# Slot sums of a soft mixture of experts as 64x32 TensorE tiles on unpadded weights

**Profile.** The page is one execution under the profiler, slowest core; times in us unless marked ns, Lnnn a source line. Parts: engine busy times, 40 slices in busy tenths (PEclk is TensorE's granted clock), DMA queues, the critical chain, the costliest instruction groups (busy, mean ns, idle before and its releaser), DMA issues.

```text
span 272.3 us, 7961 instructions
## 1 busy us (share of the span) xinstructions
PE 246.3 (90%) x3264; PEld 206.8 (76%) x3264; DVE 181.4 (67%) x458; ACT 112.9 (41%) x201; POOL 64.3 (24%) x98
## 2 busy tenths in 40 slices
PE   0459897989998999999899998999999999999995
PEld 0449886989897998988569626665767779999995
DVE  6981774879785978888558506347998866544550
ACT  4436336374837475652333005432900023444431
POOL 7422132232332335257501304320000000000000
PEclk9999998999999999999999999999999999999999
DMA  4961999999997756500999999970000001222222
GB/s 114 300 217 29 321 311 330 322 302 311 336 309 246 229 178 186 195 24 2 329 411 428 420 424 438 431 311 0 2 0 0 2 0 67 77 99 75 94 91 81
DMA packets 18595, 54.72 MB, mean 201 GB/s; under 512 B 3232, under 2 KB 10560, under 8 KB 17408
## 3 DMA queue, kind: packets, MB, share of 16 engines
q1 hardware_dynamic: 16400, 52.26, 53.8%
q10 hardware_dynamic: 2160, 1.97, 2.5%
HBM read 49.99 MB, written 4.23 MB: 199 GB/s over the span
## 4 chain that ended last, share of the span: by engine, by line
PE 58%; DVE 6%; ACT 1%; issue 1%; DVEq 0%
PE ps L1006 49%; PE ps L1222 4%; PE ps L1097 2%; DVE attn L772 1%; DVE xreg L798 1%; PE ps L1103 1%; PE ps L1228 1%; DVE attn L755 1%; DVE attn L785 1%; DVE attn L784 1%; ACT freg L632 1%; PE ps L1164 1%; PE ps L1235 0%; ACT freg L674 0%; PE ps L1155 0%
## 5 line engine op out<-in xcount | busy, mean ns | idle before, releaser
L1006 PE MATMUL ps<-attn 128*64 128x41 f32 (+3 forms) x2016 | 90.1, 250 | 6.1 <-DVE attn L772 2.2
L1006 PEld LDWEIGHTS ps<-attn 128*64 128x64 f32 (+1 forms) x2016 | 85.0, 138 | 12.7 <-issue 4.5
L510 POOL TENSOR_TENSOR attn<-attn 128x160 f32<-128x160 f32 x48 | 21.1, 462 | 73.0 <-issue 58.7
L580 ACT COPY attn<-attn 64x328 f32<-64x328 f32 x48 | 22.2, 463 | 29.6 <-DMA attn<-kk 14.9
L772 DVE SCALAR_TENSOR_TENSOR attn<-attn,small,ps 128x41 f32<-128x41 f32 x176 | 30.9, 247 | 4.4 <-PE ps L1006 4.4
L1006 PE MATMUL ps<-Whr,Phr 128*128 128x320 f32 x96 | 30.0, 313 | 0.0
L1006 PE MATMUL ps<-Whr,Plr 128*128 128x320 f32 x96 | 29.7, 309 | 0.0
L1006 PE MATMUL ps<-Wlr,Phr 128*128 128x320 f32 x96 | 29.6, 309 | 0.0
L1006 PE MATMUL ps<-woreg,tlow 128*128 128x320 f32 x96 | 26.3, 433 | 0.0
L1006 PEld LDWEIGHTS ps<-woreg,tlow 128*128 128x128 f32 x96 | 18.1, 190 | 7.8 <-issue 0.5
L755 DVE TENSOR_TENSOR attn<-ps,attn 128x512 f32<-128x512 f32 x24 | 16.5, 687 | 11.2 <-ACT attn L615 5.9
(11 more groups left out here) (165 smaller groups left out, 358.4 us busy)
## 6 DMA issues: line engine op xcount, KB each, us to landing
attn<-kk SPq DMA_DIRECT2D x24, 580.0 KB, 7.7
front<-w SPq DMA_DIRECT2D x10, 512.0 KB, 8.2
tail<-w SPq DMA_DIRECT2D x10, 512.0 KB, 8.4
xTreg<-w SPq DMA_DIRECT2D x4, 1280.0 KB, 14.0
xreg<-og SPq DMA_DIRECT2D x4, 960.0 KB, 9.2
xreg<-w SPq DMA_DIRECT2D x3, 1280.0 KB, 12.2
front<-wab SPq DMA_DIRECT2D x1, 3840.0 KB, 15.8
out<-tlow SPq DMA_DIRECT2D x24, 160.0 KB, 1.8
```

Source lines behind the costliest of these rows:

```text
L510: last = g.tensor_tensor(ksb[n % 2][:, c, 0:HU * D].rearrange("r (h e) -> r h e", h=HU), knb[n % 3][:, c], last_col[:, c].unsqueeze(2).to_ ...
L580: s.copy(vb[n % NV][rows, par, 0:VD], vdb[n % 3][rows]).then_inc(v_sb, 1)
L1006: return t_.matmul(o_, l_, r_, start=start, stop=stop)
```

**Starting point.**

- Median of three runs: 272.05 us
- Span of the profiled execution: 272.3 us
- TensorE busy: 246.3 us (90%), 3264 matmul records
- VectorE / ScalarE / GpSimd busy: 181.4 / 112.9 / 64.3 us
- Slot sums, TensorE: 96 records, 144.85 to 151.59 us
- Copies of the weights into `dz`: VectorE 3 x 690 ns, ScalarE 3 x 578 ns (medians)
- Zeros in `dz`, GpSimd: 2 x 1.38 us, from 132.0 us

**Task.**

```python
logits = x @ phi                          # 3072 x 32 slots
d = np.exp(logits - logits.max(0)); d /= d.sum(0) + 1e-09
slot_input = d.T @ x                      # 32 slots x 320 features, sums over all tokens
h = np.maximum(slot_input[e] @ w1[e], 0)  # each expert on its 4 slots
slot_out[e] = h @ w2[e]
c = softmax of the logits over the slots; out = (c @ slot_out), then a * b @ w_out
```

**Change tried.** The weights are stored once, as 32 columns on 128 partitions; the zeros and the GpSimd memsets are gone. Each piece (four chunks) is copied whole, by ScalarE, VectorE, ScalarE in turn. Each former matmul becomes two, of 64 rows and 32 columns: one for each head parity, into a bank of its own, and the four chunks of a piece go to the four groups of 32 partitions. ScalarE copies the second bank. The selection matrices are now the plain one (`C_SEL`) for both.

```diff
--- before.py
+++ after.py
@@ -212,12 +212,12 @@
         w2s = [w.rearrange("r (k n) -> r k n", k=8) for w in w2s + [front[:, 0:W2E]]]
         wabs = front[:, W2E:W2E + 5 * FF]
 
-        dz = dzreg[:, :].rearrange("r (c b n) -> r c b n", c=NC, b=B)
+        dz = dzreg[:, 0:NT * 64].rearrange("r (c b n) -> r c b n", c=NC, b=B)
         P4 = P4r[:, :].rearrange("r (t n) -> r t n", t=NT)
         hT = xTreg[:, 4 * W2E:4 * W2E + 1024].rearrange("r (k n) -> r k n", k=8)
         Lsb = freg[:, 0:S]
         dT = freg[:, S + 128:3 * S + 128].rearrange("r (c a t) -> r c a t", c=NC, a=2)
-        part = freg[:, 3 * S + 128:3 * S + 288]
+        part = freg[:, 3 * S + 128:3 * S + 448].rearrange("r (h n) -> r h n", h=2)
         Pt = [freg[:, i * 512:(i + 1) * 512].rearrange("r (k s) -> r k s", k=16) for i in range(4)]
         Pt += [xreg[:, i * 512:(i + 1) * 512].rearrange("r (k s) -> r k s", k=16) for i in range(4)]
         hsb = freg[:, 2048:3072]
@@ -284,7 +284,7 @@
 
         one = {n: sem(n) for n in (
             "logits_ps", "half_max", "logits_sb", "colmax_sb", "colmax_t", "maxrow_sb", "negmax_ps", "negmax_sb", "d_sb", "d_t",
-            "dz_zero", "p4_zero", "w4_zero", "dz_a", "dz_v", "ltok_ps", "lsub_sb", "e_tok", "ed_ready", "slot_ps", "part_sb", "seld_sb",
+            "p4_zero", "w4_zero", "dz_a", "dz_v", "ltok_ps", "lsub_sb", "e_tok", "ed_ready", "slot_ps", "part_sb", "seld_sb",
             "sT_ps", "sT_sb", "h_ps", "h_act", "h_dve", "hT_ps", "hT_act", "hT_dve", "o2_a", "ab_a", "p_ps", "pair_v", "pair_g",
             "q16", "q_sb", "q_ps", "q4_sb", "p_sb", "o2_ps", "o2_sb", "so_ps", "so_sb", "ab_ps", "ab_sb", "abT_ps",
             "abd_a", "abd_v", "z1_sb", "z2_sb", "z_sb", "z16_sb", "z16_sum", "w2_mm", "w_bank", "wh_sb", "wl_sb", "w4_ev", "w4_ps", "w4h_sb", "w4_sb", "ph_sb", "pl_sb",
@@ -533,13 +533,6 @@
                     last = g.tensor_tensor(x[:, p], x[:, p], d[:, 1, p].unsqueeze(2).to_broadcast([128, CB, D]), ALU.mult)
                 last.then_inc(last_sb, 1)
 
-            pool.wait_ge(y_ps, NB)
-            pool.wait_ge(x_ps, NB)
-            pool.wait_ge(t_sb, NB)
-            pool.wait_ge(x_sb, NU)
-            pool.wait_ge(last_sb, 2)
-            g.memset(dz[0:64, :, :, SLOTS:2 * SLOTS], 0.0)
-            g.memset(dz[64:128, :, :, 0:SLOTS], 0.0).then_inc(one["dz_zero"], 1)
             pool.wait_ge(one["ed_ready"], 1)
             for t in range(2, 18, 3):
                 pair_products(pool, g, t).then_inc(one["pair_g"], 1)
@@ -633,10 +626,11 @@
                              accum_out=dsum[a_]).then_inc(one["d_sb"], 1)
             act.wait_ge(one["lsub_sb"], 1)
             s.activation(Ed[:, :, 0:32], Ed[:, :, 0:32], ACT.Exp).then_inc(one["e_tok"], 1)
-            act.wait_ge(one["dz_zero"], 1)
-            for i in range(3):
+            for i in (0, 2):
                 act.wait_ge(one["d_t"], i + 1)
-                s.copy(dz[0:64, 4 * i:4 * i + 4, :, 0:SLOTS], dt_ps(i)[0:64]).then_inc(one["dz_a"], 1)
+                s.copy(dz[:, 4 * i:4 * i + 4], dt_ps(i)).then_inc(one["dz_a"], 1)
+            act.wait_ge(one["slot_ps"], 1)
+            s.copy(part[:, 1], ps[1][:, 0:160]).then_inc(one["part_sb"], 1)
 
             def relu():
                 act.wait_ge(one["h_ps"], 1)
@@ -876,10 +870,8 @@
             last.then_inc(one["lsub_sb"], 1)
             v_.wait_ge(one["d_sb"], 1)
             v.tensor_scalar(seld, cs[:, C_SEL:C_SEL + SLOTS], dsum[0], None, ALU.mult).then_inc(one["seld_sb"], 1)
-            v_.wait_ge(one["dz_zero"], 1)
-            for i in range(3):
-                v_.wait_ge(one["d_t"], i + 1)
-                v.tensor_copy(dz[64:128, 4 * i:4 * i + 4, :, SLOTS:2 * SLOTS], dt_ps(i)[64:128]).then_inc(one["dz_v"], 1)
+            v_.wait_ge(one["d_t"], 2)
+            v.tensor_copy(dz[:, 4:8], dt_ps(1)).then_inc(one["dz_v"], 1)
             v_.wait_ge(one["e_tok"], 1)
             v.tensor_copy(Ed[:, :, 32:64], Ed[:, :, 0:32]).then_inc(one["ed_ready"], 1)
             chain(v.reduce_sum(rsum, Ed[:, :, 0:32], AX_X))
@@ -896,7 +888,7 @@
             v.tensor_tensor(Q[:, :, 32:48].bitcast(F32R), P16, Q[:, :, 0:16], ALU.subtract).then_inc(one["q_sb"], 1)
             pairs(0, 2)
             v_.wait_ge(one["slot_ps"], 1)
-            v.tensor_copy(part, ps[0][:, 0:160]).then_inc(one["part_sb"], 1)
+            v.tensor_copy(part[:, 0], ps[0][:, 0:160]).then_inc(one["part_sb"], 1)
             v_.wait_ge(one["sT_ps"], 1)
             chain(v.tensor_scalar(rec, ps[3][:, 96:128], 1e-9, None, ALU.add))
             chain(v.reciprocal(rec, rec))
@@ -1166,30 +1158,30 @@
                     last.then_inc(one["d_t"], 1)
 
             for i in range(3):
-                pe.wait_ge(one["dz_a"], i + 1)
-                pe.wait_ge(one["dz_v"], i + 1)
-                for c2 in range(2):
-                    for b in range(B):
-                        for j in range(2):
-                            c = 4 * i + 2 * c2 + j
-                            last = mm(ps[0][64 * j:64 * j + 64, 0:160], dz[:, c, b], xtok[:, b, c],
-                                      start=(i + c2 + b == 0), stop=(i == 2 and c2 == 1 and b == B - 1))
+                if i == 1:
+                    pe.wait_ge(one["dz_v"], 1)
+                else:
+                    pe.wait_ge(one["dz_a"], i // 2 + 1)
+                for b in range(B):
+                    for j in range(4):
+                        for hp in range(2):
+                            rows = slice(64 * hp, 64 * hp + 64)
+                            last = mm(ps[hp][32 * j:32 * j + 32, 0:160], dz[rows, 4 * i + j, b], xtok[rows, b, 4 * i + j],
+                                      start=(i + b == 0), stop=(i == 2 and b == B - 1))
             last.then_inc(one["slot_ps"], 1)
-            keep_clock(ps[1], GAP_PART)
-            pe.wait_ge(one["part_sb"], 1)
+            keep_clock(ps[6], GAP_PART)
+            pe.wait_ge(one["part_sb"], 2)
             pe.wait_ge(one["seld_sb"], 1)
             pe.wait_ge(one["negmax_sb"], 1)
 
-            def selh(hp):
-                return cs[:, C_SELH + SLOTS * hp:C_SELH + SLOTS * (hp + 1)]
-
+            sel = cs[:, C_SEL:C_SEL + SLOTS]
             for hp in range(2):
-                mm(ps[3][:, 32 * hp:32 * hp + 32], part[:, 0:128], selh(hp))
+                mm(ps[3][:, 32 * hp:32 * hp + 32], part[:, hp, 0:128], sel)
             for j in range(4):
-                mm(ps[3][32 * j:32 * j + 32, 64:96], part[:, 128:160], selh(j % 2))
+                mm(ps[3][32 * j:32 * j + 32, 64:96], part[:, j % 2, 128:160], sel)
             mm(ps[3][:, 96:128], ones, seld).then_inc(one["sT_ps"], 1)
 
-            keep_clock(ps[1], GAP_SLOTS)
+            keep_clock(ps[6], GAP_SLOTS)
             pe.wait_ge(one["sT_sb"], 1)
             pe.wait_ge(one["ed_ready"], 1)
```

**Outcome.** The kernel now needs 1.1% more time.

The changed kernel takes 275.27 us (median of five, 273.92 to 278.31) against 272.05 us (five, 271.57 to 273.26): a ratio of 1.0109, 95% interval 1.0068 to 1.0149. It is slower by about 3 us. The ratio leaves out the execution of 278.31 us, which counts as slow.

What follows compares the result with a forecast made beforehand. TensorE was taken to bound the stretch through the slot sums: these fall from 6.74 to some 6.0 us, 0.7 us less, and the gain carries through the experts, so 272.05 - 0.6 gives about 271.5 us, range 270.6 to 272.7.

Steps and rivals of the forecast that it cites:

- The floor of 29 to 32 ns: Slot sums on TensorE: each record in a long burst costs 29 to 32 ns, so 192 take 5.6 to 6.1 us.
- had turned down 3.3: Slot sums: if eight tiles ran side by side and only columns counted, some 3.3 us; not expected, as records have a floor.
- VectorE's chain as a cap: VectorE's copy of the sums stands behind its chain up to the pair products, capping the gain near 1.1 us.
- The way to slower that I named: Slot sums: 64-row tiles don't overlap or records cost more, at 42 ns 8.1 us, kernel about 273.4 us; slower had chance 0.11.
- The first copy of weights: Weight copy before the sums: almost no gain, as ScalarE's whole piece takes about as long as its half (1.53 us for three).
- GpSimd's memsets: GpSimd's memsets, removed by the change: long done and free, so no gain from removing them.

**Why the prediction was wrong.**

I forecast 271.5 us, in a range of 270.6 to 272.7, and gave slower a chance of 0.11. The kernel takes 275.27 us. Two steps of the sum failed. It let TensorE run through the sums at its own pace as soon as the data were there, with no term for the arrival of instructions: that term measured 2.94 us, and 5.8 us with the lower clock behind it. And it took 29 to 32 ns for a record on the new tiles, which measured 18 ns.

**The main cause, which the forecast didn't have: TensorE ran out of instructions in the middle of the slot sums.** The sums have 192 matmul records with as many weight loads in the trace, where the kernel before had 96 of each. After 158 of them TensorE stood 2.94 us with all data there, and then ran at half clock for nearly 7 us. The stop sits at a fixed place of the instruction stream: with 32 extra matmul records far ahead it came after record 126, and with 94 extra ones right behind record 192, which fits ends of blocks 128 records (256 instructions) apart. It depends on what the DMA engines do: with the load of the experts' second weights held back until the sums were done it was 0.76 us. And without it the kernel wins: with 60 extra records far ahead, and both copies of the sums on ScalarE, it took 271.01 us, where the kernel before took 272.75 us (ratio 0.9938, 0.9911 to 0.9966) and, with the same 60 records, 273.40. Moving the copies alone left the stop (3.16 us) and 275.62 us.

In the trace one packet of 0.02 MB passes on the instruction queue some 2.5 us before TensorE resumes at 147.89 us. The DMA view of the changed kernel from 145.0 to 145.5 us (packets, MB, share of the 16 engines):

```profile
q8 instruction: 1, 0.02, 12.7%
```

A block ends at record 158, so the one before it ended at record 30, near 142.6 us by 18 ns a record. The same count in every traced execution of the full sums that has such a stop (us):

| Changed kernel | Block before ends, by count | Packet starts | TensorE resumes |
|---|---|---|---|
| as it is | 142.6 | 145.4 | 147.89 |
| 32 extra records | 143.9 | 146.1 | 148.54 |
| 94 extra records | 145.6 | 148.8 | 151.40 |
| both copies on ScalarE | 145.8 | 148.7 | 151.24 |
| loads held back | 143.8 | 144.3 | 146.88 |

From the packet's start to the resume it is 2.5 to 2.6 us in all five. What the load of weights changes is the time before: 2.2 to 3.2 us under full load, 0.5 us with the loads held back. So, if a block is asked for when the one before it ends, it takes 4.6 to 5.8 us under load and 3.1 us without. With 60 extra records the packet starts at 143.0 us (both copies on ScalarE), which makes its block ready near 145.6 us, and record 98, where the old block ends, passes only near 146.1 us: hence no stop. At 18 ns a record 128 records last 2.3 us, at 70 ns 9 us: the kernel before has block ends too and no stop in its sums. The Trainium skill, "Runtime: NRT & Kernel Launch", section "Instruction fetch mechanics", says that instructions come in blocks of 16 KiB, 256 instructions each, the next one while the current one runs. The traces agree, by the distance of the stops and by the packets: the queue carried 27 of them, 0.44 MB, and 3360 matmul records with as many weight loads fill 26.3 such blocks. The Trainium skill also says there that the cost of a block's end is mostly hidden, which this kernel contradicts with its 2.94 us.

**The floor of 29 to 32 ns that I gave every matmul record: right for the tiles it was read from, wrong for the new ones.** I read it from 41-column matmuls on 128x64 tiles in the attention. Measured with the sums cut to 41 columns, it is 30 ns there but 10 ns on 64x32 tiles. With 160 columns the new ones cost 18 ns, about a quarter of the old 70 ns. So eight tiles do run side by side, and the sums take 3.5 us without the stop, where I forecast 6.0 and had turned down 3.3. The Trainium skill, "TensorE: Matmul & The Clock Gate", section "Why this matters for your kernels", says that small row and column tiles compose; the 18 ns agree. The error also made the danger look smaller than it is: at my pace of 30 ns a block would have lasted 3.8 us in place of 2.3. But even 3.8 us is less than the 4.6 to 5.8 us that a block took under load, and I never asked how fast instructions can come.

**VectorE's chain as a cap: right, and it holds behind the stop.** I had said that VectorE's copy of the sums, which stands behind a chain of its other work, limits the gain to 1.1 us however fast the sums are. With the 60 extra records alone the sums took 3.49 us, but VectorE copied its bank 1.9 us after ScalarE had begun its own. Counted from the first transpose, that copy came 1.4 us earlier than in the kernel before and the experts' first layer began 1.0 us earlier. The clock then fell, and the kernel took 272.88 us, no faster than the kernel before. I had the wait, but not the fall of the clock after it. How much of the 1.0 us the clock took, and how much the padding, no run separates.

**The clock: not in the forecast.** After the stop the last 34 records took 1.2 us longer than at the pace of the others, the way to the first layer 1.3 and that layer 0.4, together 2.9 us in the profiled execution. Some 0.4 of it is the start after a stop, since those records took 1.00 us even at full clock with the weights held back, and also after the stop of 3.16 us in the kernel with both copies on ScalarE; the rest, 2.5 us, goes with the clock at 0.50 to 0.51. With the stop itself they are 5.8 us, against a gain of 3.3, which leaves the 2.5 us by which the stretch from the first transpose to the end of the first layer got longer.

**The way to slower that I named (64-row tiles that don't overlap, 42 ns a record) didn't happen.** The sums with their stop take 7.6 us, near the 8.1 us that I had given for that case, but by another mechanism. **The first copy of weights**, now a whole piece in place of a half, gave almost nothing, as forecast (0.07 us), and **GpSimd's memsets**, now gone, were free, as forecast: they ended at 134.8 us in the kernel before, 9 us before the first copy.

**What to carry to other kernels.**

When a change makes TensorE's instructions smaller and more, check the pace of the stream as well as the work: where a burst passes 256 instructions in less time than a block takes to arrive (here some 5 us while weights are loading, 3 us on quiet DMA engines, both by count), expect a stop with "issue" as its reason, at a place that depends on the number of instructions ahead. Padding can move it, but any edit ahead of it moves it again. A stop of 2.9 us here cost 2.5 us more through the clock. And with the stop gone the faster stage paid only when the copy that reads it no longer stood behind a long chain on VectorE.

**What was not expected of the hardware.**

- The clock after a pause: after 2.94 us of idling TensorE ran at 0.50 to 0.51 for nearly 7 us, from the first record on; after 3.16 us (both copies on ScalarE) it ran at 1.00 for some 1.6 us more before it fell; after 0.76 us it stayed at 1.00 in the profiled execution. With a stop of 2.16 us in the profiled execution, the mean clock was lower in three executions of ten.
- What delays a block of instructions under load is the time until its packet starts (2.2 to 3.2 us against 0.5), not the time from there on (2.5 to 2.6 us in all).
- A record costs 10 ns on 64x32 tiles and 30 ns on 128x64 tiles with 41 columns; by which of rows and columns, no run tells.
- In both kernels with 41 columns VectorE took 2.2 and 2.5 us for two casts that take 0.63 us elsewhere. That added 1.6 and 1.9 us to TensorE's wait for the copy of the sums. What held VectorE is open; GpSimd's memset of 2.66 us was running when they began in these two kernels, and in the changed kernel they were done 4 us before it.
